# Linear attention and two MLPs in one kernel: circular buffers for raw q and k, and casts moved between engines in the opening

### Which function is being tuned?

```python
# q, k, v: (1, 6016, 256) fp32; w_in 256x2048, w_out (here w_mid) 2048x256,
# w_gate and w_val 256x1536, the second w_out 1536x256
qn = q / (norm(q, axis=1) + 1e-06)          # norms over the 6016 tokens
kn = k / (norm(k, axis=1) + 1e-06)
s = kn.T @ qn / tau                         # 256 x 256 scores
a = exp(s - s.max(-1)); a /= a.sum(-1) + 1e-09
x = v @ a                                   # 6016 x 256
h = x @ w_in
x = (h * clip(h + 3, 0, 6) / 6) @ w_mid
g = x @ w_gate
out = (g * sigmoid(g) * (x @ w_val)) @ w_out
```

### What does the change do?

Raw q and k each lie in one buffer of sixteen tiles, and a chunk takes the next tiles in the circle, whatever its size; a load waits only for the chunks whose tiles it overwrites. The first tile goes to place 3, so that no chunk wraps around. Semaphores of the loads go round by 8 instead of 4. In the fold ScalarE casts a fifth piece of w_mid (after the seventh piece of eff), and the list of casts beside the first block begins with the piece behind it. The Exp table is loaded right behind the second square root, ahead of the copy of the second half of the scores; the two scaled diagonals q_diag are written by VectorE instead of ScalarE. TensorE's transposes of v for block 0 are in both versions.

```diff
-    RAWS = 4
+    RAW_TILES = 4 * CH
+    LOADS = 8
+    chunk_at = [sum(chunk_tokens[0:c]) for c in range(CHUNKS)]
+    PLACE = CH - sum(FIRST) % CH
+
+    def placed(c):
+        return (PLACE + chunk_at[c]) % RAW_TILES
+
+    def overwritten(c):
+        last = chunk_at[c] + chunk_tokens[c] - 1 - RAW_TILES
+        return sum(at <= last for at in chunk_at)
...
-        q_raw = [sb(f"q_raw{n}", [P, CH, C], F32, early) for n in range(RAWS)]
-        k_raw = [sb(f"k_raw{n}", [P, CH, C], F32, early) for n in range(RAWS)]
+        q_raw, k_raw = (sb(n, [P, RAW_TILES, C], F32, early) for n in ("q_raw", "k_raw"))
...
+        def tiles_of(raw, c):
+            return raw[:, placed(c):placed(c) + chunk_tokens[c], :]
...
-                slot = c % RAWS
-                if c >= RAWS:
-                    sp.wait_ge(chunk_cut, c - RAWS + 1)
-                    sp.wait_ge(squared, c - RAWS + 1)
-                sp.dma_start(k_raw[slot][:, 0:n, :], k_v[:, t0:t0 + n, :])\
-                    .then_inc(k_loaded[slot], 16)
+                if overwritten(c):
+                    sp.wait_ge(chunk_cut, overwritten(c))
+                    sp.wait_ge(squared, overwritten(c))
+                sp.dma_start(tiles_of(k_raw, c), k_v[:, t0:t0 + n, :])\
+                    .then_inc(k_loaded[c % LOADS], 16)
...
-            act.wait_ge(tau_ident_ready, 1)
-            act.wait_ge(inv_q_ready, 1)
-            for m in range(CT):
-                nc.scalar.activation(q_diag[:, m, :], tau_ident[:, :], ACT.Copy,
-                                     scale=inv_q[:, m:m + 1]).then_inc(q_diag_ready, 1)
+            load_table(ACT.Exp, 1)
             nc.scalar.activation(score[:, 1, :], S_HIGH[1], ACT.Copy).then_inc(high_copied, 1)
-            load_table(ACT.Exp, 1)
...
+            MID_EARLY = 5
...
                     opening_vt(w - 4)
+                elif w < CT + MID_EARLY:
+                    mid_rows(w - CT)
...
-            opening_casts = iter([(mid_rows, n) for n in range(4, F1 * CT // PIECE)] +
+            opening_casts = iter([(mid_rows, n) for n in range(MID_EARLY, F1 * CT // PIECE)] +
...
             inverse(q_norms, q_norms_ready, inv_q, inv_q_ready)
+            dve.wait_ge(tau_ident_ready, 1)
+            dve.wait_ge(inv_q_ready, 1)
+            for m in range(CT):
+                nc.vector.tensor_scalar(q_diag[:, m, :], tau_ident[:, :], inv_q[:, m:m + 1], None,
+                                        ALU.mult).then_inc(q_diag_ready, 1)
             inverse(k_norms, k_norms_ready, inv_k, inv_k_ready)
```

More of the change, by code:

```diff
@@ L52, in attention_mlp_mlp @@
     assert sum(chunk_tokens) == TPP
-    RAWS = 4
+    RAW_TILES = 4 * CH
[7 more added lines that the diff above has]
+        return sum(at <= last for at in chunk_at)
+    assert all(placed(c) + n <= RAW_TILES for c, n in enumerate(chunk_tokens))
     PARTS = 4
@@ L192, in attention_mlp_mlp @@
         EFF = [*X2, *Y]
-        q_loaded = [sem(f"q_loaded{n}") for n in range(RAWS)]
-        k_loaded = [sem(f"k_loaded{n}") for n in range(RAWS)]
+        q_loaded = [sem(f"q_loaded{n}") for n in range(LOADS)]
+        k_loaded = [sem(f"k_loaded{n}") for n in range(LOADS)]
         win_loaded = [sem(f"win_loaded{n}") for n in range(IN_PIECES)]
@@ L298, in _ @@
             for c, n in enumerate(chunk_tokens):
-                slot = c % RAWS
-                if c >= RAWS:
-                    sp.wait_ge(chunk_cut, c - RAWS + 1)
-                    sp.wait_ge(squared, c - RAWS + 1)
-                sp.dma_start(k_raw[slot][:, 0:n, :], k_v[:, t0:t0 + n, :])\
-                    .then_inc(k_loaded[slot], 16)
+                if overwritten(c):
[3 more added lines that the diff above has]
+                    .then_inc(k_loaded[c % LOADS], 16)
                 if c >= BY_ACT:
-                    sp.dma_start(q_raw[slot][:, 0:n, :], q_v[:, t0:t0 + n, :])\
-                        .then_inc(q_loaded[slot], 16)
+                    sp.dma_start(tiles_of(q_raw, c), q_v[:, t0:t0 + n, :])\
+                        .then_inc(q_loaded[c % LOADS], 16)
                 t0 += n
@@ L417, in _ @@
             for c, n in enumerate(chunk_tokens[0:BY_ACT]):
-                act.dma_start(q_raw[c][:, 0:n, :], q_v[:, t0:t0 + n, :]).then_inc(q_loaded[c], 16)
+                act.dma_start(tiles_of(q_raw, c), q_v[:, t0:t0 + n, :]).then_inc(q_loaded[c], 16)
                 t0 += n
             def chunk(c, n):
-                slot, part = c % RAWS, c % PARTS
-                act.wait_ge(k_loaded[slot], 16 * (c // RAWS) + 16)
+                part = c % PARTS
+                act.wait_ge(k_loaded[c % LOADS], 16 * (c // LOADS) + 16)
                 if c >= PARTS:
                     act.wait_ge(chunk_used, c - PARTS + 1)
-                nc.scalar.activation(k_part(part, n, 0), split_channels(k_raw[slot][:, 0:n, :]),
+                nc.scalar.activation(k_part(part, n, 0), split_channels(tiles_of(k_raw, c)),
                                      ACT.Copy).then_inc(k_hi_ready, 1)
-                act.wait_ge(q_loaded[slot], 16 * (c // RAWS) + 16)
+                act.wait_ge(q_loaded[c % LOADS], 16 * (c // LOADS) + 16)
                 if c:
-                    nc.scalar.activation(parts[part][:, 0:n, QH, :], q_raw[slot][:, 0:n, :],
+                    nc.scalar.activation(parts[part][:, 0:n, QH, :], tiles_of(q_raw, c),
                                          ACT.Copy).then_inc(q_hi_ready, 1)
@@ L433, in chunk @@
                     act.wait_ge(sums_updated, c - SQUARES + 1)
-                nc.scalar.activation(q_sq[c % SQUARES][:, 0:n, :], q_raw[slot][:, 0:n, :],
+                nc.scalar.activation(q_sq[c % SQUARES][:, 0:n, :], tiles_of(q_raw, c),
                                      ACT.Square).then_inc(squared, 1)
@@ L628, in chunk @@
             def chunk(c, n):
-                slot, part = c % RAWS, c % PARTS
+                part = c % PARTS
                 if c == 0:
-                    dve.wait_ge(q_loaded[slot], 16)
-                    step(nc.vector.tensor_copy(parts[part][:, 0:n, QH, :], q_raw[slot][:, 0:n, :]))
+                    dve.wait_ge(q_loaded[0], 16)
+                    step(nc.vector.tensor_copy(parts[part][:, 0:n, QH, :], tiles_of(q_raw, c)))
                     after()
@@ L635, in chunk @@
                 cut_k = nc.vector.tensor_tensor(
-                    k_part(part, n, 1), split_channels(k_raw[slot][:, 0:n, :]),
+                    k_part(part, n, 1), split_channels(tiles_of(k_raw, c)),
                     k_part(part, n, 0).bitcast(F32), ALU.subtract)
@@ L641, in chunk @@
                     dve.wait_ge(q_hi_ready, c)
-                nc.vector.tensor_tensor(parts[part][:, 0:n, QL, :], q_raw[slot][:, 0:n, :],
+                nc.vector.tensor_tensor(parts[part][:, 0:n, QL, :], tiles_of(q_raw, c),
                                         parts[part][:, 0:n, QH, :].bitcast(F32), ALU.subtract)\
```

### What did one profiled run look like?

How to read it: one execution, slowest core, us unless ns; L and a number is a source line. 1 busy time by engine, 2 the same in 40 slices (tenths; PEclk the granted TensorE clock), 3 DMA queues, 4 the chain that set the end, 5 groups by cost and what they waited for, 6 DMA issues and landing times.

```text
span 1166.8 us, 14432 instructions
## 1 busy us (share of the span) xinstructions
PE 1155.5 (99%) x5270; PEld 971.2 (83%) x5270; DVE 570.2 (49%) x846; ACT 499.0 (43%) x829; POOL 43.1 (4%) x42
## 2 busy tenths in 40 slices
PE   8999999999999999999999999999999999999998
PEld 7987888888888888888888888888888888888998
DVE  8876345435535535535534543543553553553443
ACT  8876434424424434523433433442443442443342
POOL 0154200000000000000000000000000000000000
PEclk9999999999999999999999999999999999999999
DMA  9840001001001001000000000100100100000000
GB/s 344 299 123 19 1 16 21 1 0 36 0 0 36 0 0 36 0 0 18 18 0 18 18 0 12 24 0 0 36 0 0 31 0 0 19 1 1 19 1 14
DMA packets 58009, 33.90 MB, mean 29 GB/s; under 512 B 48512, under 2 KB 52864, under 8 KB 57984
## 3 DMA queue, kind: packets, MB, share of 16 engines
q1 hardware_dynamic: 56896, 32.97, 9.7%
q10 hardware_dynamic: 1088, 0.59, 0.2%
HBM read 27.39 MB, written 6.16 MB: 29 GB/s over the span
## 4 chain that ended last, share of the span: by engine, by line
PE 97%; DMA 1%; DVE 1%; ACT 0%; POOL 0%; issue 0%; SPq 0%; DVEq 0%
PE ps L969 55%; PE pair L1003 22%; PE y L1003 16%; PE ps L844 2%; DMA k_raw<-in_k 1%; PE ps L850 1%; PE ps L852 1%; PE pair L947 0%; PE y L947 0%; PE y L1025 0%; PE ps L1058 0%; PE pair L1025 0%; DVE parts L635 0%; DVE parts L642 0%; ACT parts L426 0%; ACT factor L552 0%
## 5 line engine op out<-in xcount | busy, mean ns | idle before, releaser
L568 ACT ACTIVATE act_hi<-act_full 128x512 fp32r<-128x512 f32 (+1 forms) x336 | 209.4, 623 | 350.2 <-DVE act_full L778 205.4
L758 DVE TENSOR_TENSOR act_lo<-act_full,act_hi 128x512 fp32r<-128x512 f32 (+1 forms) x336 | 232.3, 691 | 233.1 <-ACT act_hi L568 233.1
L778 DVE TENSOR_TENSOR act_full<-factor,ps 128x512 f32<-128x512 f32 (+1 forms) x144 | 97.4, 676 | 231.8 <-PE ps L969 230.6
L769 DVE SCALAR_TENSOR_TENSOR act_full<-factor,ps 128x512 f32<-128x512 f32 (+1 forms) x192 | 129.3, 673 | 103.6 <-ACT factor L552 102.5
L552 ACT ACTIVATE factor<-ps 128x512 f32<-128x512 f32 (+1 forms) x192 | 113.1, 589 | 141.5 <-PE ps L969 141.5
L969 PE MATMUL ps<-vt_hi,eff_lo 128*128 128x512 f32 (+1 forms) x384 | 147.6, 384 | 0.0
L969 PE MATMUL ps<-vt_hi,eff_hi 128*128 128x512 f32 (+1 forms) x384 | 147.6, 384 | 0.0
L559 ACT ACTIVATE factor<-ps 128x512 f32<-128x512 f32 (+1 forms) x144 | 84.7, 588 | 145.0 <-PE ps L969 143.7
L1003 PE MATMUL pair<-act_hi,mid_hi 128*128 128x512 f32 (+1 forms) x380 | 146.4, 385 | 0.2 <-DVE act_lo L758 0.2
L1003 PE MATMUL pair<-act_hi,mid_lo 128*128 128x512 f32 (+1 forms) x380 | 146.3, 385 | 0.0
L969 PE MATMUL ps<-vt_lo,eff_hi 128*128 128x512 f32 (+1 forms) x384 | 145.7, 384 | 0.0
(11 more groups left out here) (141 smaller groups left out, 1310.1 us busy)
## 6 DMA issues: line engine op xcount, KB each, us to landing
v_nat<-in_v SPq DMA_DIRECT2D x44, 128.0 KB, 3.0
out<-y_nat SPq DMA_DIRECT2D x44, 128.0 KB, 2.7
k_raw<-in_k SPq DMA_DIRECT2D x9, 512.0 KB, 8.3
q_raw<-in_q SPq DMA_DIRECT2D x9, 512.0 KB, 9.2
win_raw<-in_moe_w_in SPq DMA_DIRECT2D x8, 256.0 KB, 9.3
mid_raw<-in_moe_w_out SPq DMA_DIRECT2D x4, 512.0 KB, 9.3
gate_raw<-in_moe_w_gate SPq DMA_DIRECT2D x2, 768.0 KB, 5.6
val_raw<-in_moe_w_val SPq DMA_DIRECT2D x2, 768.0 KB, 5.2
```

The source lines that it names most:

```text
L568: nc.scalar.activation(act_hi[:, slot, 0:w], act_full[t % 2][:, 0:w], ACT.Copy)\
L758: nc.vector.tensor_tensor(act_lo[:, slot, 0:w], act_full[t % 2][:, 0:w], act_hi[:, slot, 0:w].bitcast(F32), ALU.subtract)\
L769: nc.vector.scalar_tensor_tensor(act_full[t % 2][:, 0:w], factor[:, 0:w], 1.0, H[bank_of(b)][:, 0:w], ALU.min, ALU.mult)\
L778: nc.vector.tensor_tensor(act_full[t % 2][:, 0:w], factor[:, 0:w], H[bank_of(b + 1)][:, 0:w], ALU.mult)\
```

### How fast was the old version?

| | us |
|---|---|
| time before, median of 3 runs | 1166.32 (1164.77 to 1166.57) |
| the profiled execution, its own time | 1168.6 |
| its span in the trace | 1166.8 |
| TensorE busy | 1155.5 (99%) |
| VectorE busy | 570.2 (49%) |
| ScalarE busy | 499.0 (43%) |
| GpSimd busy | 43.1 (4%) |

### What was expected?

TensorE was taken to set the end. Savings of 2.3 + 1.7 us in the opening and 2.5 + 1.9 us in the first block sum to 8.4 us, giving 1158.0 us, between 1155.0 and 1162.5.

### Faster or slower?

The kernel needs nearly the same time, 0.47% less.

| | us |
|---|---|
| time after, median of 5 runs | 1160.20 (1159.70 to 1160.27) |
| time before, median of 5 runs beside it | 1166.28 (1163.94 to 1166.57) |
| ratio, 95% interval | 0.9953 (0.9939 to 0.9968) |
| span of the trace after (before: 1166.8) | 1158.5 |

The account below looks back on a forecast made before the run.

Parts of the forecast that it names:

- The second MLP's start: First block: TensorE's wait for the last w_val piece, 2.5 us, and slow matmuls after it, 1.9 us, should go.
- The opening: First load of four tiles: 2.3 us of wait and 1.7 us of half clock go, kept to the Gram sums' end.
- The fold: Moving the Exp table and q_diag was counted as nothing, because TensorE has work there.
- The strongest adverse case: Early loads crowd, small chunks land 2.56 us late, w_win pieces stop TensorE in fold: 1168.9 us; slower chance 0.03.

### Why the forecast held in one place and not in the other

The change makes the kernel 6.1 us faster (1160.20 against 1166.28 us), and most of it is the fifth piece of w_mid: that alone takes the kernel to 1161.41 us, 4.4 us below the 1165.83 us of the runs beside it. The circular buffers alone take it to 1164.72 us, 1.1 us. The change without its two moves in the fold took 1160.60 us, so they are worth about 0.4 us. 4.4 + 1.1 + 0.4 = 5.9 us, where the change measured 6.1 us against the runs beside it and 5.6 us against 56 later runs of the kernel before. The parts are less certain than their sum looks: by the intervals of the ratios the first lies between 3.1 and 6.1 us, the second between 0.8 and 2.8 us.

**The second MLP's start: right.** The forecast said that TensorE's wait of 2.5 us for the last piece of w_val and 1.9 us of slow matmuls behind it would go, 4.4 us in sum. Measured with the fifth piece alone: 4.4 us. In the trace after the change the last w_val piece is ready a tile earlier and 42 matmuls take 9.52 us instead of 14.01 us. The clock's part was shown apart: with matmuls put into the wait, whose result nobody reads, the granted clock stayed at 1.00 and the same place took 12.37 us, 1.64 us less. So of the forecast's 1.9 us of slow matmuls about 0.3 us is not the clock: 36 matmuls took 8.45 us there at a clock of 1.00, and six elsewhere take 1.36 us. The place gives 2.85 us in an execution whose clock holds (12.37 less 9.52) and 4.49 us in one whose clock falls, so that the forecast and the medians both come to 4.4 us is in part luck.

**The opening: right in kind, wrong in size.** This is the step that failed: 2.3 us of a wait for the first load of four tiles, and 1.7 us of half clock behind it, 4.0 us in sum, all of it kept to the end of the Gram sums (the sums over the chunks of q and k that TensorE makes in the opening). Measured with the circular buffers alone: 1.1 us by the medians (1.9 us by the ratio, its interval 0.8 to 2.8 us). The traces show two things that made it less. First, the wait and the slow stretch were there in the trace that the forecast read, but that execution was not the usual one. In three later traces with the old buffers and the old order of loads ScalarE waited 1.07, 1.41 and 1.18 us for this load instead of 2.56 us, and the granted clock stayed at 1.00 in the 20 us behind it (in the last of the three TensorE had been given matmuls for the wait). In the second trace of the unchanged kernel TensorE took up the four-tile chunks at 16.11 us, against 17.67 us in the first one and 15.18 us after the change, and began the first MLP at 65.38 us, against 68.47 and 64.63 us. So in that execution, near the median with 1165.47 us, the opening and the fold have 0.75 us to give, and in the one first traced 3.84 us; the 3.09 us between the two are nearly all of the 3.13 us by which their times differ. Of 56 further runs of the kernel before only four had the traced one's clock of 0.996, at 1167.81 to 1168.67 us.

Second, the earlier start was not kept. The forecast took all three engines to be without a gap from there on. In the trace with the circular buffers alone, ScalarE began the third chunk of four tiles 1.43 us earlier than in the second trace of the kernel before, but the fourth only 0.31 us and the fifth 0.05 us earlier: the load of the fourth landed at 23.48 us with the circular buffers and at 23.4 us without, and now ScalarE waited for it. TensorE began the first MLP at 65.30 us, against 65.38 us. In that trace the wait had moved from the first large load to the fourth. In the trace after the whole change the fourth chunk waits too (it begins at 21.82 us, 0.72 us ahead of the 22.54 us). It is not peculiar to the circular buffers: in two traces with the old ones, that of the fifth piece alone and that of the load held back, ScalarE waited 0.66 and 0.54 us for the fourth load, and the first MLP began at 67.27 and 66.66 us. Why that load lands no earlier, no run shows.

The sign of the first stood in the table ahead of the forecast: the profiled execution took 1168.6 us, and the median was 1166.32 us. Those 2.3 us were in some of the rows that the sum was made of, those of the opening, and the sum, 8.4 us, was taken off the median all the same. It fits the distance of the two traces (8.3 us) and overstates that of the medians by 2.3 us.

**The fold: forecast at nothing, measured at about 0.4 us.** The forecast counted nothing for the earlier table load and for q_diag on VectorE, as TensorE has work there. Without the two moves the kernel took 1160.60 us instead of 1160.20 us, and in its trace the first MLP begins at 65.13 us instead of 64.63 us; whether that is the moves or the spread of the loads is open.

**The strongest adverse case did not come.** Crowding of the early loads would have made the small chunks late; with the change ScalarE began the last of them at 9.90 us, against 9.75 us in the trace before, and took up the next chunk at 11.51 us without a wait. TensorE had no wait for GpSimd's w_win pieces in the fold. What did come, in a smaller size, is the late fourth load of four tiles. The loads run at 398 to 405 GB/s with a DMA share above 1.0 from 10 to 30 us. The Trainium skill (DMA: Bandwidth & Descriptors, Specifications) gives 435 GB/s as the ceiling of the fabric; the trace stays below it, and near it.

What stays open is why the first load of four tiles landed late in the first traced execution and what took the clock down there. Holding the load back by one chunk was to show it, but the load, issued 1.7 us later, was there as early as before, and the time stayed (1166.27 us, ratio 1.0005, 0.9996 to 1.0015).

### What carries over to other kernels?

Before a sum is read off a trace, set the profiled execution's own time beside the median: if they differ by as much as a term of the sum, find the rows that hold the difference, or read a second trace. A wait that comes from the order of the program (the casts here, one per tile) returned at the same size in all four traces that had it (2.5 to 2.6 us) and can be counted in full; a wait for a load, and a slow clock behind any wait, differ from one execution to the next. A wait for one load that is removed can come back at a later load: follow the loads on until the stretch ends before counting an earlier start in full. A short wait in front of a long stretch of TensorE is worth removing for both parts, here by moving one cast into a stage where ScalarE has room.

### What did the runs show of the hardware?

The fall of the clock is not a fixed price of a wait. The wait of about 2.5 us for w_val was followed by a mean granted clock of 0.83 in the stretch from 110 to 120 us in the second trace of the kernel before (part of it at half rate; 36 matmuls in 10.08 us), and by 1.00 in the trace of the kernel whose first large load was held back (36 matmuls in 8.46 us after a wait of 2.54 us). The Trainium skill (TensorE: Matmul & The Clock Gate, What's actually happening) says that a gate sets the array's clock by how busy the array has been, at half or at full rate; the traces agree that TensorE stood still before each fall, and that with matmuls in the waits none came. They also show that equal waits at the same point of the program do not always bring it. The kernel before spread over 4.8 us in 56 runs (1163.90 to 1168.67 us); with the waits filled it spread over 1.1 us in 11 runs, and with the waits gone, after the change, over 0.6 us in five.
